# Loading q and k two tokens to a partition in the first batch of a fused attention and two-layer MLP kernel

## The chip, the cores and the metric

The kernel runs on one core of one Trainium2 chip. The metric is the device time of one execution in microseconds. Five engines each work through their own list of instructions: TensorE (PE, matmuls), VectorE (DVE), ScalarE (ACT), GpSimd (POOL) and SyncE (SP, which only issues DMAs here). They wait for each other by semaphores. PE writes to PSUM; the other engines and the 16 DMA engines move data between PSUM, the on-chip buffer (SBUF) and memory.

## The reference

```python
# q, k, v: [4, 8, 768, 64]; mem_k, mem_v: [4, 8, 8, 64]; all float32
for c in range(768 // 32):                     # chunks of 32 queries
    keys = [8 memory tokens] + tokens [32*c - 16, 32*c + 40) that exist
    scores = (q_c @ keys.T) / 8
    out_c = softmax(scores) @ values
x = out.transpose(0, 2, 1, 3).reshape(3072, 512)
h = x @ w_in                                   # [3072, 1024]
solu = h * softmax(h)
ln = (solu - mean) / sqrt(var + 1e-6) * g_ln
x2 = ln @ w_out                                # [3072, 512]
h2 = x2 @ w2_in                                # [3072, 2048]
out = (h2 * clip(h2 + 3, 0, 6) / 6) @ w2_out   # [3072, 512]
```

## The kernel before, in words

Attention runs in tiles of 96 queries, eight tiles to a batch and four batches. A tile needs its 96 query tokens and a window of 120 key tokens and 8 memory tokens, 128 in all. q and k are loaded with a token to a partition: `q_in` is [96 tokens, 2 slots, 8 heads, 64], so that one contiguous piece of memory is 64 float32, 256 bytes. The window of keys goes in as four pieces of rows (`window_pieces`: 56, 8, 24 and 32 rows), since the eight memory tokens sit in rows 56 to 63, in the middle of the window; each piece is one DMA (`load_rows`). Two slots take even and odd tiles.

Scores need q and k with the head dimension on partitions. PE turns them: `turn` does four transposes of two heads each against the identity matrix `ident`, into one PSUM bank; ACT copies the bank out (`copy_q`, which also scales, and `copy_k`). Then for a tile n: `scores` on PE, the maximum on DVE (`max_half`), the exponentials on ACT (`exp_half`, eight instructions to a tile), the division on DVE (`scale_half`), the transpose of the probabilities on PE (`turn_half`), the copy on ACT (`copy_half`), and the product with v on PE (`attend`). Scores of tile n+1 wait until the exponentials of tile n have been read out of their banks.

The first batch (`first_batch` in each engine's section) is written out by hand as a list for each engine. In it, the hidden layer of the MLP (`hidden_part`, float32r matmuls in three passes of high and low parts) is woven between the attention steps, and `keep_busy` puts matmuls with no use for their result where PE would stand idle. Four tiles of the last batch are turned ahead in the first one (`turn_ahead_q`, `turn_ahead_k`, loaded into `q_raw` and `k_raw`), copied by ACT and kept in memory. So the first batch has 24 turns: q and k of eight tiles and of four tiles ahead.

DMAs of q, k and v are issued by SP in a hand-written order; ACT issues part of k of tile 0. POOL requests the MLP's weights (`load_weights`), rounds them to their high part (`high_weights`) and computes some of the low parts; DVE computes the low parts of `w_in`. POOL's first request waits for q of tile 0:

```python
            pool.wait_ge(fixed_ready, HALF_READY)
            pool.wait_ge(q_in_here[0], 16)
```

After the first batch come three batches driven by loops, and then the second MLP (lines 1147 and 1408), in which neither q nor k occurs.

Of the kernel before, what the change touches and what calls it, by code (L numbers as in the profile page):

```python
# [18 lines left out]
def attention_solu_hardswish(  # L19
# [58 lines left out]
    VFIRST = 2  # L78
    AHEAD = 4
    PIECES = 4  # L80
    MEM = slice(56, 64)
# [7 lines left out]
    with ExitStack() as ctx:  # L89
# [4 lines left out]
        def at(name, kb, shape, dt):  # L94
            return nc.alloc_sbuf_tensor_at(name, shape, dt, offset=base + int(kb * KB))
# [96 lines left out]
        def sem(name):  # L192
            return ctx.enter_context(nc.semaphore(name))
# [29 lines left out]
        scores_done = sem("scores_done")  # L223
        score_cleared = sem("score_cleared")
        score_edged = sem("score_edged")
# [133 lines left out]

        IDENT_READY, THREE_READY, HALF_READY = 2, 3, 4  # L360


# [3 lines left out]
        def ahead_tile(e):  # L366
            return TILES - AHEAD + e

        def raw_count(e):
            return 16 * (PIECES * (e // 2 + 1) + e // 2 + 2)  # L370

# [5 lines left out]
        def k_loads(n):  # L377
            if is_ahead(n):
                return 1
            return PIECES if is_joined(n) else window_loads(n // TILES, n % TILES)  # L380

# [43 lines left out]
        def load_memory(queue, dst, mem, here, b, t):  # L425
            queue.dma_start(dst[MEM, t % 2], mem[b].rearrange("h s d -> s h d")).then_inc(here[t % 2], 16)

        def load_before_start(queue, dst, src, here):
            queue.dma_start(dst[0:LEFT, 0], src[0, :, 0:LEFT, :].rearrange("h s d -> s h d")).then_inc(here[0], 16)
# [29 lines left out]
        def _(sp):  # L459
# [18 lines left out]
            def load_k(b, t):  # L478
                n = TILES * b + t
                if n >= 2 and is_ahead(n - 2):  # L480
                    sp.wait_ge(scores_done, 2 * n - 2)
                elif n >= 2:
                    sp.wait_ge(qk_turned, 2 * n - 2)
                if is_ahead(n):
                    sp.dma_start(k_back[t % 2][:, :, :], k_dram[n - NA + AHEAD]).then_inc(k_in_here[t % 2], 16)
                    return
                if is_joined(n):
                    load_rows(sp, k_in, k, k_in_here, b, t, gap=CHUNK)
                    return
                load_window(sp, k_in, k, mem_k, k_in_here, b, t)  # L490

            def load_ahead_q(e):
                t = ahead_tile(e)
                sp.wait_ge(w_lo_done, 2)
                if e >= 2:
                    sp.wait_ge(ahead_turned, 2 * e - 3)
                sp.dma_start(q_raw[:, e % 2], q[B - 1, :, TQ * t:TQ * (t + 1), :].rearrange("h s d -> s h d")
                             ).then_inc(raw_here[e % 2], 16)

            def load_ahead_k(e):  # L500
                sp.wait_ge(w_lo_done, 2)
                if e >= 2:
                    sp.wait_ge(ahead_turned, 2 * e - 2)
                load_rows(sp, k_raw, k, raw_here, B - 1, ahead_tile(e))
                if e < 2:
                    load_memory(sp, k_raw, mem_k, raw_here, B - 1, e)

# [180 lines left out]
        def _(pool):  # L688
# [60 lines left out]
            pool.wait_ge(fixed_ready, HALF_READY)  # L749
            pool.wait_ge(q_in_here[0], 16)  # L750

# [235 lines left out]
        def _(pe):  # L987
            def turn(ps, src, width, turned=qk_turned):
# [5 lines left out]
                last.then_inc(turned, 1)  # L994

            def turn_q(t, ps):
                pe.wait_ge(q_in_here[t % 2], 16 * (t // 2 + 1))
                turn(ps, q_in[:, t % 2], TQ)

            def turn_k(t, ps):  # L1000
                pe.wait_ge(k_in_here[t % 2], kv_here(0, t))
                turn(ps, k_in[:, t % 2], NK)
# [24 lines left out]
            def scores(n, very_first):  # L1027
# [7 lines left out]
                if very_first:  # L1035
                    pe.wait_ge(score_cleared, 2)
                else:
                    pe.wait_ge(sexp_done, 2 * n)
# [399 lines left out]
        @block.scalar  # L1438
        def _(act):
            def copy_q(n, ps):  # L1440
                act.wait_ge(qk_turned, 2 * n + 1)
                nc.scalar.mul(q_t[:, :, :], ps[0][:, 0:KD * TQ], SCALE).then_inc(qk_copied, 1)

            def copy_k(n, ps):
                act.wait_ge(qk_turned, 2 * n + 2)
                if not is_joined(n):
                    nc.scalar.copy(k_t[0][:, :, :], ps[1][:, 0:KD * NK]).then_inc(qk_copied, 1)
                    return
# [9 lines left out]
            def copy_ahead_q(e):  # L1458
                act.wait_ge(ahead_turned, 2 * e + 1)
                nc.scalar.mul(q_ahead[:, e], ahead_ps[:, 0:KD * TQ], SCALE).then_inc(ahead_copied, 1)  # L1460

            def copy_ahead_k(e):
                act.wait_ge(ahead_turned, 2 * e + 2)
                nc.scalar.copy(k_ahead[e][:, :, :], ahead_ps[:, 0:KD * NK]).then_inc(ahead_copied, 1)

# [102 lines left out]
            def first_batch():  # L1568
                load_rows(act, k_in, k, k_in_here, 0, 0, (0, 1))
                load_memory(act, k_in, mem_k, k_in_here, 0, 0)  # L1570
                load_before_start(act, k_in, k, k_in_here)
                act.wait_ge(fixed_ready, THREE_READY)
# [196 lines left out]
        def _(dve):  # L1769
# [3 lines left out]
            def clear_scores():  # L1773
                for half in range(2):
                    nc.vector.memset(score_ps[:, HB * half:HB * (half + 1), :], MASKED).then_inc(score_cleared, 1)

# [242 lines left out]
            def batch(b, last=False, start=0):  # L2019
                for kk in range(start, TILES):  # L2020
# [190 lines left out]
```

## Time and profile before

| | us |
|---|---|
| median of 3 runs | 902.49 |
| lowest and highest | 900.86, 902.79 |
| profiled execution, whole time | 903.32 |
| its span, first to last instruction | 901.5 |
| PE busy in it | 876.4 (97%) |
| DVE, ACT, POOL busy | 646.7, 460.5, 263.8 |

A busy share is an average over stages that have different limits. The chain of waits is the chain of work that ended last, followed back from the last instruction, and shows which engine set the time at each point. In a timeline row the bracket says how long the engine was idle before the row and what ended the wait. An ordinary float32 matmul is recorded as two instructions, a transpose as one. PE rows are pipelined: the duration of a merged row ends with the tail of its last matmul, so the distance to the next row's start, or the duration in the chain, tells what a group costs.

### The profile page before, as it was taken

What the parts mean: (1) busy time and instruction counts of PE and PEld (TensorE: products, weight loads), DVE (VectorE), ACT (ScalarE), POOL (GpSimd) and SP (SyncE); (2) the same over time, 40 slices, a digit from 0 to 9 for tenths busy, and PEclk for the clock granted to TensorE, in tenths of its full rate; (3) what the DMA queues carried; (4) which work ended last, traced back from release to release, by engine and by line L of the source; (5) the groups of instructions that cost most, each with busy time, mean ns of one, the idle gap of its engine ahead of it and who ended that gap; (6) DMA issues with size and microseconds to landing.
All of it is one profiled execution on the core that took longest, in us unless ns stands there. A gap on an engine that the chain in (4) does not pass through costs nothing.

```text
span 901.5 us, 18748 instructions
## 1 busy us (share of the span) xinstructions
PE 876.4 (97%) x7170; PEld 792.1 (88%) x7170; DVE 646.7 (72%) x1054; ACT 460.5 (51%) x1129; POOL 263.8 (29%) x308
## 2 busy tenths in 40 slices
PE   6899999999999999999999999999999999999998
PEld 5778988898888989899888888888799999999998
DVE  4768768787666778857685545554898887979784
ACT  5667555656565554537674555545754333333331
POOL 2474355465241453550122333223510000000000
PEclk8999999999999999999999999999999999999999
DMA  9965265554644474477733333333996434354341
GB/s 194 192 147 159 73 181 162 178 173 135 176 131 133 121 231 149 155 262 286 268 114 138 129 118 129 136 140 109 352 371 237 151 102 157 96 162 140 118 141 47
DMA packets 143496, 148.56 MB, mean 165 GB/s; under 512 B 91194, under 2 KB 102970, under 8 KB 142394
## 3 DMA queue, kind: packets, MB, share of 16 engines
q1 hardware_dynamic: 130272, 102.12, 37.3%
q0 software_dynamic: 7920, 38.94, 12.5%
q10 hardware_dynamic: 5226, 6.44, 2.2%
q8 instruction: 52, 0.85, 0.4%
q14 instruction: 26, 0.21, 0.1%
HBM read 89.92 MB, written 57.54 MB: 164 GB/s over the span
## 4 chain that ended last, share of the span: by engine, by line
PE 83%; DMA 5%; DVE 5%; ACT 3%; POOL 2%; issue 1%; SPq 1%; ACTq 0%; POOLq 0%; DVEq 0%
PE banks L1408 25%; PE banks L1147 25%; PE banks L1099 20%; PE banks L1114 3%; PE banks L1073 3%; PE banks L1044 2%; PE banks L991 2%; PE banks L1052 2%; PE banks L1090 2%; ACT prob L1497 1%; DMA xs_raw<-x_scratch 1%; POOL x_mix L897 1%; DMA x_mix<-x_scratch 1%; DMA x_mix_scratch<-x_mix 1%; DVE prob L1806 1%
## 5 line engine op out<-in xcount | busy, mean ns | idle before, releaser
L1408 PE MATMUL banks<-vs,gs 128*128 128x256 f32 x2016 | 242.8, 283 | 0.9 <-DMA vs<-v_split_scratch 0.8
L1408 PEld LDWEIGHTS banks<-vs,gs 128*128 128x128 f32 x2016 | 242.2, 192 | 1.6 <-DVE gs L1771 1.1
L1147 PE MATMUL banks<-xs,ws 128*128 128x512 f32 x1008 | 230.6, 390 | 0.5 <-ACT part L1550 0.2
L1147 PEld LDWEIGHTS banks<-xs,ws 128*128 128x128 f32 x1008 | 188.2, 188 | 41.6 <-issue 1.9
L1728 ACT CAST gs<-gs_raw 128x1792 fp32r<-128x1792 f32 x48 | 81.4, 1697 | 124.0 <-DVE gs_raw L2104 124.0
L1099 PE MATMUL banks<-y_t,w_out 128*128 128x384 f32 x768 | 141.1, 338 | 0.0
L1099 PEld LDWEIGHTS banks<-y_t,w_out 128*128 128x128 f32 x768 | 133.1, 188 | 0.8
L1099 PE MATMUL banks<-w_in,x_t 128*128 128x512 f32 x480 | 114.8, 395 | 1.1 <-DVE solu L1853 1.1
L1099 PEld LDWEIGHTS banks<-w_in,x_t 128*128 128x128 f32 x480 | 88.7, 188 | 19.9 <-DVE solu L1853 1.3
L2104 DVE TENSOR_TENSOR gs_raw<-gs_raw 128x256 f32<-128x256 f32 x192 | 82.2, 429 | 31.8 <-DMA gs_raw<-g_scratch 26.7
L1771 DVE TENSOR_TENSOR gs<-gs_raw,gs 128x1792 fp32r<-128x1792 f32 (+2 forms) x50 | 97.5, 1953 | 0.0
L1566 ACT ACTIVATE relu<-part,small 128x512 f32<-128x512 f32 x72 | 52.2, 724 | 86.1 <-DVE part L1895 86.0
L1497 ACT ACTIVATE prob<-banks,small 96x128 f32<-96x128 f32 x256 | 89.6, 370 | 9.3 <-DVE small L1786 9.3
L1904 DVE SCALAR_TENSOR_TENSOR part<-relu,part 128x512 f32<-128x512 f32 x72 | 53.7, 745 | 44.4 <-ACT relu L1566 44.4
L1895 DVE TENSOR_TENSOR part<-part,banks 128x512 f32<-128x512 f32 x72 | 49.4, 686 | 43.4 <-PE banks L1147 43.1
L1806 DVE TENSOR_TENSOR prob<-prob,small 96x512 f32<-96x512 f32 x64 | 56.3, 879 | 1.9
L941 POOL TENSOR_TENSOR ws<-ws_raw,ws 128x256 fp32r<-128x256 f32 x42 | 34.6, 835 | 74.1 <-ACT ws L1529 74.1
L1472 ACT COPY prob_t<-banks 128x384 f32<-128x384 f32 x64 | 28.3, 482 | 53.3 <-PE banks L1052 49.4
L1497 ACT ACTIVATION_READ_ACCUMULATOR prob<-banks,small 96x1 f32 x256 | 53.6, 209 | 0.0
L1839 DVE TENSOR_REDUCE small<-banks 128x1 f32<-128x1024 f32 x24 | 29.3, 1221 | 26.2 <-PE banks L1099 18.0
L1550 ACT COPY part<-banks 128x512 f32<-128x512 f32 x72 | 41.7, 579 | 12.1 <-PE banks L1147 11.0
L1786 DVE TENSOR_REDUCE small<-banks 96x4 f32<-96x512 f32 x64 | 42.1, 681 | 7.6 <-PE banks L1044 6.4
(104 smaller groups left out, 1012.7 us busy)
## 6 DMA issues: line engine op xcount, KB each, us to landing
g_scratch<-part SPq DMA_DIRECT2D x96, 256.0 KB, 2.0
gs_raw<-g_scratch SPq DMA_DIRECT2D x45, 512.0 KB, 4.0
x_scratch<-x_out ACTq DMA_DIRECT2D x32, 192.0 KB, 3.8
out_dram<-o_stage SPq DMA_DIRECT2D x11, 512.0 KB, 5.7
q_in<-in_q_dram SPq DMA_DIRECT2D x28, 192.0 KB, 3.0
v_split_scratch<-v_split POOLq DMA_DIRECT2D x3, 1792.0 KB, 7.6
ws<-w_split_scratch SPq DMA_DIRECT2D x21, 256.0 KB, 6.2
vs<-v_split_scratch SPq DMA_DIRECT2D x3, 1792.0 KB, 10.2
```

The lines of the kernel that those rows point to most:

```text
L1099: mm = pe.matmul(psum, stationary(a, kc), moving(m, kc), start=(x == 0), stop=(x == len(passes) - 1))
L1147: mm = pe.matmul(ps, ws[:, W_OF[i], a, kc, :], xs[g][X_OF[i]][:, m, kc, :], start=(fresh and x == 0), stop=(x == len(passes) - 1), skip_gr ...
L1408: mm = pe.matmul(m_ps[i][:, s, :], gs[x][:, a, G_OF[i], s * P:(s + 1) * P], vs[p][:, m, V_OF[i], :], start=(p == 0 and s == 0 and y == 0), ...
L1497: last = nc.scalar.activation(prob[n % 2][:, h, :], score_ps[:, h, :], ACT.Exp, bias=smax[:, h:h + 1], accum_out=ssum[:, h:h + 1])
L1566: nc.scalar.activation(relu[r][:, :], src, ACT.Relu, bias=three).then_inc(relu_done[kind], 1)
L1728: nc.scalar.copy(gs[n % NGS][:, HI, :, :], gs_raw[n % NGS][:, :, :]).then_inc(gs_hi_done, 1)
L1771: return nc.vector.tensor_tensor(dst, src, hi.bitcast(F32), ALU.subtract)
L1786: nc.vector.tensor_reduce(smax[:, hs], score_ps[:, hs, :], AX_X, ALU.max, negate=True).then_inc(smax_done, 1)
L1806: nc.vector.tensor_tensor(prob[n % 2][:, hs, :], prob[n % 2][:, hs, :], srec[:, hs].unsqueeze(2).broadcast_to([TQ, HB, NK]), ALU.mult).the ...
L1895: nc.vector.tensor_tensor(part[e][:, :], part[e][:, :], ps, ALU.add).then_inc(sum_done[kind], 1)
L1904: nc.vector.scalar_tensor_tensor(out=part[e][:, :], in0=relu[r][:, :], scalar=6.0, in1=acc_ps[g] if kind == 21 else part[e][:, :], op0=ALU ...
L2104: nc.vector.tensor_tensor(gs_raw[x][:, to, :], gs_raw[x][:, a, :], gs_raw[x][:, b, :], op).then_inc(gt_done, 1)
```

## The change

For tiles 0 to 5 of the first batch, and for the four tiles turned ahead, q and k are loaded with two neighbouring tokens to a partition: a contiguous piece is 128 float32, 512 bytes. q takes 48 partitions, the key window 64 (the pieces before and behind the memory tokens are one DMA each, and the memory tokens one). Even tiles use partitions 0 to 63, odd ones 64 to 127, of `q_two` and `k_two`, which lie where `q_in` and `k_in` lie. The loads of q and k of tile 6 therefore wait until those of tile 5 have been turned.

A turn is now `turn_pairs`: for each of eight heads and each of two tokens a matmul of its own with 64 output partitions, against a slice of the identity (`q_order`), or for k against a matrix `order` that also puts the key rows where the scores want them. DVE builds `order` ahead of its first work with eight small copies. ACT's copies out of PSUM read with a stride that puts the two tokens of a pair side by side. POOL's wait for q of tile 0 is gone. The semaphore `score_cleared` becomes `fixed_by_dve`. Tiles 6 and 7 and all later batches are as before.

```diff
+    PAIRED = 6
+        q_two = at("q_two", 136, [P, H, 2, D], F32)
+        k_two = at("k_two", 140, [P, H, 2, D], F32)
+        order = at("order", 162.5, [P, NK // 2], F32)
-        q_raw = at("q_raw", 184, [TQ, 2, H, D], F32)
-        k_raw = at("k_raw", 188, [P, 2, H, D], F32)
+        q_raw = at("q_raw", 184, [P, H, 2, D], F32)
+        k_raw = at("k_raw", 188, [P, H, 2, D], F32)
...
+        def half_of(ap, s, pairs):
+            return ap[P // 2 * s + pairs.start:P // 2 * s + pairs.stop]
+
+        def load_pairs(queue, dst, src, here, s, at_pair):
+            pairs = slice(at_pair, at_pair + src.shape[1] // 2)
+            queue.dma_start(half_of(dst, s, pairs).rearrange("p h j d -> p h (j d)"),
+                            src.rearrange("h (p j) d -> p h (j d)", j=2)).then_inc(here[s], 16)
+
+        def load_key_pairs(queue, dst, here, b, t, pieces=(0, 1)):
+            first = TQ * t - LEFT
+            for x in pieces:
+                lo, hi = (max(0, -first), 56) if x == 0 else (56, min(WIN, S - first))
+                load_pairs(queue, dst, k[b, :, first + lo:first + hi, :], here, t % 2, (lo if x == 0 else 64) // 2)
...
+                if n < PAIRED:
+                    load_pairs(sp, q_two, q[b, :, TQ * t:TQ * (t + 1), :], q_in_here, t % 2, 0)
+                    return
+                if n == PAIRED:
+                    sp.wait_ge(qk_turned, 2 * n - 1)
...
             def first_batch():
                 load_q(0, 0)
-                load_rows(sp, k_in, k, k_in_here, 0, 0, (2, 3))
+                load_key_pairs(sp, k_two, k_in_here, 0, 0, (1,))
...
             pool.wait_ge(fixed_ready, HALF_READY)
-            pool.wait_ge(q_in_here[0], 16)
...
+            def turn_pairs(ps, src, s, moving, turned=qk_turned):
+                width = moving.shape[1]
+                for h in range(H):
+                    rows = slice(D * (h % 2), D * (h % 2 + 1))
+                    for j in range(2):
+                        x = 2 * (h // 2) + j
+                        last = pe.matmul(ps[rows, x * width:(x + 1) * width],
+                                         half_of(src, s, slice(0, width))[:, h, j, :], moving,
+                                         start=True, stop=True, skip_group_check=True)
+                last.then_inc(turned, 1)
...
-                turn(ahead_ps, q_raw[:, e % 2], TQ, ahead_turned)
+                turn_pairs(ahead_ps, q_raw, e % 2, q_order(e % 2), ahead_turned)
...
-                turn(ahead_ps, k_raw[:, e % 2], NK, ahead_turned)
+                turn_pairs(ahead_ps, k_raw, e % 2, k_order(e % 2), ahead_turned)
...
+                if n < PAIRED:
+                    nc.scalar.mul(split_pairs(q_t[:, :, :]), turned_pairs(ps[0], TQ), SCALE).then_inc(qk_copied, 1)
+                    return
...
+            def order_keys():
+                dve.wait_ge(fixed_ready, IDENT_READY)
+                for s in range(2):
+                    left = P // 2 * s
+                    for to, of, cols in ((0, 0, 32), (32, 36, 12), (44, 32, 4), (48, 48, 16)):
+                        rows = slice(left, left + P // 2)
+                        last = nc.vector.tensor_copy(order[rows, to:to + cols], ident[rows, left + of:left + of + cols])
+                last.then_inc(fixed_by_dve, 1)
+
+            order_keys()
             clear_scores()
```

PE, the start of the program. `ident` rows on L1175 (L1240 after) are `keep_busy`, L991 is `turn`, L1044 (L1109) the scores. Before:

```order
L1175 MATMUL banks<-ident 128x128 x8
L991 MATMUL banks<-ident,q_in 128x96 x4
L991 MATMUL banks<-ident,k_in 128x128 x4
L991 MATMUL banks<-ident,q_in 128x96 x4
L1044 MATMUL banks<-k_t_58,q_t 32x64 x4
```

And now:

```order
L1240 MATMUL banks<-ident 128x128 x8
L1042 MATMUL banks<-ident,q_two 64x48 x16
L1042 MATMUL banks<-order,k_two 64x64 x16
L1042 MATMUL banks<-ident,q_two 64x48 x16
L1109 MATMUL banks<-k_t_58,q_t 32x64 x4
```

Nothing has changed its place on PE; each group of four transposes has become sixteen matmuls of half the width and half the height.

SP, the start of the program: the requests for q and k of tile 0, q and k of tile 1 and q of tile 2. Before:

```order
L475 DMA q_in<-in_q_dram 96x8x64
L422 DMA k_in<-in_k_dram 24x8x64
L422 DMA k_in<-in_k_dram 32x8x64
L475 DMA q_in<-in_q_dram 96x8x64
L422 DMA k_in<-in_k_dram 56x8x64
L422 DMA k_in<-in_k_dram 8x8x64
L422 DMA k_in<-in_k_dram 24x8x64
L422 DMA k_in<-in_k_dram 32x8x64
L426 DMA k_in<-in_mem_k_dram 8x8x64
L475 DMA q_in<-in_q_dram 96x8x64
```

And now:

```order
L442 DMA q_two<-in_q_dram 48x8x128
L442 DMA k_two<-in_k_dram 32x8x128
L442 DMA q_two<-in_q_dram 48x8x128
L442 DMA k_two<-in_k_dram 28x8x128
L442 DMA k_two<-in_k_dram 32x8x128
L442 DMA k_two<-in_mem_k_dram 4x8x128
L442 DMA q_two<-in_q_dram 48x8x128
```

Seven requests stand where ten stood, and the pieces are twice as long and half as many.

## Rows read from the trace of the kernel before

**Rows 1.** The page: busy us of each engine (share of the span).
```profile
PE 876.4 (97%) x7170; PEld 792.1 (88%) x7170; DVE 646.7 (72%) x1054; ACT 460.5 (51%) x1129; POOL 263.8 (29%) x308
```

**Rows 2.** The chain of waits, 0 to 31 us: start, duration, what.
```profile
2.08 4.31 DMA k_in<-in_k_dram
...
9.72 2.78 ACT prob L1497 x16
...
16.74 2.89 ACT prob L1497 x16
...
21.69 0.85 PE banks L991 x4
...
30.91 4.16 PE banks L1114 x18
```

**Rows 3.** The chain of waits, 57 to 87 us: turns of k and q, scores, attention.
```profile
57.48 0.44 PE banks L991 x4
...
59.30 0.33 PE banks L991 x4
...
84.96 0.67 PE banks L1044 x46
85.63 0.88 PE banks L1073 x16
```

**Rows 4.** Timeline of PE: start, duration, instructions, idle before.
```profile
1.53 3.78 PE L1175 MATMUL banks<-ident 128*128 128x128 f32 x16 [1.53 <-POOL small L748]
5.11 0.81 PE L991 MATMUL banks<-ident,q_in 96*128 96x96 f32 x4
6.44 0.66 PE L991 MATMUL banks<-ident,k_in 128*128 128x128 f32 x4 [0.52 <-DMA k_in<-in_k_dram]
...
7.77 0.74 PE L1044 MATMUL banks<-k_t,q_t 64*32 64x64 f32 x48 [0.34 <-ACT k_t L1447]
...
8.93 1.06 PE L1175 MATMUL banks<-ident 128*128 128x128 f32 x8
12.63 1.10 PE L1044 MATMUL banks<-k_t,q_t 64*32 64x64 f32 x48 [2.65 <-ACT prob L1497]
...
15.26 0.96 PE L991 MATMUL banks<-ident,k_in 128*128 128x128 f32 x4
```

**Rows 5.** The same timeline, 39 to 80 us: where PE waited.
```profile
39.23 0.52 PE L1052 MATMUL banks<-ident,prob 96*128 96x96 f32 x4 [0.35 <-DVE prob L1806]
...
42.11 5.71 PE L1114 MATMUL banks<-w_in,x_t 128*128 128x512 f32 x24 [0.19 <-DVE x_t L1771]
...
51.85 0.52 PE L1052 MATMUL banks<-ident,prob 96*128 96x96 f32 x4 [1.78 <-DVE prob L1806]
...
68.03 2.30 PE L1114 MATMUL banks<-w_in,x_t 128*128 128x512 f32 x9 [0.79 <-DVE x_t L1771]
...
79.15 0.52 PE L991 MATMUL banks<-ident,q_in 96*128 96x96 f32 x4 [0.95 <-DVE y_t L1771]
```

**Rows 6.** Busy time by stretch: PE, PEld, DVE, ACT, POOL, granted clock, DMA.
```profile
13.00:14.00 1.00, 1.00 (x44) 0.83 (x32) 0.17 (x1) 0.00 (x0) 0.00 (x0) 0.50 1.16 211
...
20.00:21.00 1.00, 1.00 (x49) 0.83 (x38) 0.65 (x4) 0.00 (x0) 0.00 (x0) 0.50 1.20 306
...
54.00:55.00 1.00, 1.00 (x9) 0.86 (x5) 1.00 (x3) 0.75 (x5) 0.06 (x1) 0.50 0.73 169
```

**Rows 7.** DMA queues, 0 to 5 us, then 5 to 10 us: packets, MB, share.
```profile
q1 hardware_dynamic: 1892, 0.47, 48.6%
...
q0 software_dynamic: 144, 0.52, 32.7%
```

**Rows 8.** Timeline of all engines, 0 to 12 us: DVE, POOL and ACT.
```profile
0.91 1.02 DVE L1775 MEMSET banks<- 96x512 f32 x2 [0.91 <-PEq L2199]
...
5.35 0.72 POOL L698 DMA_DIRECT2D w_first<-in_moe_w_in_dram  x1 [3.79 <-DMA q_in<-in_q_dram]
...
11.14 0.17 DVE L1796 TENSOR_SCALAR small<-small 96x4 f32<-96x4 f32 x1 [0.87 <-ACT prob L1497]
```

More of the change, by code:

```diff
@@ L360, in attention_solu_hardswish @@
         IDENT_READY, THREE_READY, HALF_READY = 2, 3, 4
+        ORDER_READY, SCORES_CLEARED = 1, 3
         def is_ahead(n):
@@ L369, in raw_count @@
         def raw_count(e):
[L370 removed]
+            return 16 * (3 * (e // 2 + 1) + 1)
         def is_joined(n):
@@ L379, in k_loads @@
                 return 1
+            if n < PAIRED:
+                return 2 + (1 if n < 2 else 0) + (1 if n == 0 else 0)
+            if n < PAIRED + 2:
+                return PIECES + 1
             return PIECES if is_joined(n) else window_loads(n // TILES, n % TILES)
@@ L426, in load_memory, with load_memory_pairs @@
             queue.dma_start(dst[MEM, t % 2], mem[b].rearrange("h s d -> s h d")).then_inc(here[t % 2], 16)
+        def half_of(ap, s, pairs):
[9 more added lines that the diff above has]
+                load_pairs(queue, dst, k[b, :, first + lo:first + hi, :], here, t % 2, (lo if x == 0 else 64) // 2)
+        def load_memory_pairs(queue, dst, here, b, s):
+            load_pairs(queue, dst, mem_k[b], here, s, MEM.start // 2)
         def load_before_start(queue, dst, src, here):
@@ L486, in load_k @@
                     return
+                if n < PAIRED:
+                    load_key_pairs(sp, k_two, k_in_here, b, t)
+                    if t == 1:
+                        load_memory_pairs(sp, k_two, k_in_here, b, t)
+                    return
+                if n == PAIRED:
+                    sp.wait_ge(qk_turned, 2 * n)
+                if n < PAIRED + 2:
+                    load_rows(sp, k_in, k, k_in_here, b, t)
+                    load_memory(sp, k_in, mem_k, k_in_here, b, t)
+                    return
                 if is_joined(n):
@@ L994, in turn, with q_order, k_order @@
                 last.then_inc(turned, 1)
+            def turn_pairs(ps, src, s, moving, turned=qk_turned):
[8 more added lines that the diff above has]
+                last.then_inc(turned, 1)
+            def q_order(s):
+                return ident[P // 2 * s:P // 2 * s + TQ // 2, P // 2 * s:P // 2 * s + TQ // 2]
+            def k_order(s):
+                return order[P // 2 * s:P // 2 * (s + 1), :]
             def turn_q(t, ps):
                 pe.wait_ge(q_in_here[t % 2], 16 * (t // 2 + 1))
-                turn(ps, q_in[:, t % 2], TQ)
+                if t < PAIRED:
+                    turn_pairs(ps, q_two, t % 2, q_order(t % 2))
+                else:
+                    turn(ps, q_in[:, t % 2], TQ)
             def turn_k(t, ps):
-                pe.wait_ge(k_in_here[t % 2], kv_here(0, t))
-                turn(ps, k_in[:, t % 2], NK)
+                if t == 0:
+                    pe.wait_ge(fixed_by_dve, ORDER_READY)
+                pe.wait_ge(k_in_here[t % 2], k_in_count(t))
+                if t < PAIRED:
+                    turn_pairs(ps, k_two, t % 2, k_order(t % 2))
+                else:
+                    turn(ps, k_in[:, t % 2], NK)
             def turn_ahead_q(e):
                 pe.wait_ge(raw_here[e % 2], raw_count(e))
-                turn(ahead_ps, q_raw[:, e % 2], TQ, ahead_turned)
+                turn_pairs(ahead_ps, q_raw, e % 2, q_order(e % 2), ahead_turned)
             def turn_ahead_k(e):
-                turn(ahead_ps, k_raw[:, e % 2], NK, ahead_turned)
+                turn_pairs(ahead_ps, k_raw, e % 2, k_order(e % 2), ahead_turned)
             def turn_qk(b, t, i, u):
@@ L1445, in copy_k @@
                 act.wait_ge(qk_turned, 2 * n + 2)
+                if n < PAIRED:
+                    nc.scalar.copy(split_pairs(k_t[0][:, :, :]), turned_pairs(ps[1], NK)).then_inc(qk_copied, 1)
+                    return
                 if not is_joined(n):
@@ L1459, in copy_ahead_q @@
                 act.wait_ge(ahead_turned, 2 * e + 1)
-                nc.scalar.mul(q_ahead[:, e], ahead_ps[:, 0:KD * TQ], SCALE).then_inc(ahead_copied, 1)
+                nc.scalar.mul(split_pairs(q_ahead[:, e]), turned_pairs(ahead_ps, TQ), SCALE).then_inc(ahead_copied, 1)
             def copy_ahead_k(e):
                 act.wait_ge(ahead_turned, 2 * e + 2)
-                nc.scalar.copy(k_ahead[e][:, :, :], ahead_ps[:, 0:KD * NK]).then_inc(ahead_copied, 1)
+                nc.scalar.copy(split_pairs(k_ahead[e][:, :, :]), turned_pairs(ahead_ps, NK)).then_inc(ahead_copied, 1)
             def copy_qk(n):
@@ L1774, in clear_scores @@
                 for half in range(2):
-                    nc.vector.memset(score_ps[:, HB * half:HB * (half + 1), :], MASKED).then_inc(score_cleared, 1)
+                    nc.vector.memset(score_ps[:, HB * half:HB * (half + 1), :], MASKED).then_inc(fixed_by_dve, 1)
             def max_half(n, half):
```

23 lines of the change are left out of this document (14 added, 9 removed).

## The prediction

> **What bounds the kernel now.** I read the page first: PE is busy for 97% of the span [rows 1], so what makes PE slower costs time unless it falls into one of PE's waits. The change touches only the first 80 us or so, so the next view is the chain of waits there. It begins with the DMA of k of tile 0, which ends at 6.39 (2.08 and 4.31) [rows 2]. From there to about 31 us it is a relay between PE and ACT: turn, copy, scores, 2.8 us of exponentials, again scores and turn, again exponentials. PE is idle in part of that, but each turn of tiles 0 to 3 stands on the relay, as the reader sees by the turn of k of tile 3 in the chain itself [rows 2]. From 30.91 on the chain is mostly PE's own work. The timeline of PE gives its waits there: 0.35, 0.19, 1.78, 0.79 and 0.95 us [rows 5]. That is all the cover there is. Only the first DMA stands on the chain before 31 us; later q, k and w_in are there when wanted.
>
> The clock matters too. In the rows by stretch PE was granted 0.50 of its clock, the 1.2 GHz level, around 13, 20 and 54 us [rows 6], each time after a wait: of 2.65 us, of about the length of the exponentials at 16.74 (2.89), and of 1.78 us [rows 2, 4, 5], and 2.4 GHz otherwise. The first matmuls from 1.53 on took 236 ns each and those at 8.93 took 133 [rows 4], so the start too ran at about half speed.
>
> **What a turn costs.** At full clock four transposes take 0.33 us for q and 0.44 for k [rows 3]. The new turn is 16 real float32 matmuls, 32 recorded instructions, with 64 output partitions, alternating between two halves of the columns of the array. That form is not in the trace; three rows bound it.
> - Attention: eight matmuls of 96 columns, also 64 outputs and two halves, 0.88 us [rows 3]. q's turn moves the same 768 columns (16 x 48), so 0.88; k's 16 x 64 = 1024 columns, so 1.17.
> - From below, the scores: 46 to 48 instructions in 0.67 us, 14 ns each [rows 3], in six different parts of the array. 32 x 14 = 0.45 us for each turn, which is 0.12 and 0.01 more than now.
> - From above, no overlap at all: `keep_busy` takes 1.06 us for four matmuls of 128 columns [rows 4], 2.07 ns a column; 768 columns are 1.59 us, 1024 are 2.12, which is 1.26 and 1.68 more than now.
>
> The attention row is nearest in form: 1.59 us of columns went through in 0.88, so its two halves overlap nearly fully. But a turn has twice as many weight loads, and heads come in runs of two in one half. I take 0.90 for q and 1.20 for k, that is 0.57 and 0.76 more than now.
>
> In both forms the weights of one turn all sit in the same rows of the array. The Trainium skill says (TensorE: Matmul & The Clock Gate, Part 3: Packing small matmuls — row/col tiling) that a weight load runs beside a matmul in flight only where the row group is another one. By that rule the turns would be nearer to the case without overlap. The attention row, where all rows are used and the overlap is still there, speaks against it; the result of the rule is the first rival.
>
> **The sum, first stage (0 to 31 us).**
> - Tile 0: PE is in `keep_busy` until about 4.9 (the transposes' first row is 5.11 [rows 4]), so q, landed or not, is not turned earlier. At first it runs at the low clock: 0.90 becomes about 1.4, to 6.3. k follows to 7.5, against 7.11 before (6.44 and 0.66): +0.4. The earlier landing of k is eaten by this.
> - q of tile 1 is now in front of the scores: 7.5 + 0.9 = 8.4 against 7.77 [rows 4]: in sum +0.6. k of tile 1: +0.76, in sum +1.4 at the first exponentials.
> - q and k of tile 2 follow the wait of 2.65 us at the low clock [rows 4, 6]. The low stretch of 12.8 to 16 covers scores and both turns before; now q's turn takes 1.8 us in it instead of 0.66 or so, and k's falls mostly behind it: scores to 15.1, q to 17.0, `keep_busy`, k to 18.9, against 16.24 (15.26 and about 0.96). In sum +2.7.
> - Tile 3: q is beside exponentials. k is on the chain: +0.3 to +1.5 if the clock falls again as at 20 us, about -0.3 if it doesn't, since PE's wait is now shorter. I take +0.5. Sum of the stage: **+3.2**.
>
> **Second stage (31 to 80 us), PE bound.** Twelve turns: q and k of tiles 4 and 5, and the eight ahead.
> - Up to 42.11: three of q and two of k, 3 x 0.57 + 2 x 0.76 = 3.2, less the waits of 0.35 and 0.19: +2.7.
> - k of tile 5 (0.76) falls ahead of the wait of 1.78 us for DVE, which is behind the hidden layer before it, and is hidden. q ahead behind it: +0.57.
> - Two of q and two of k up to 68.03: 2.66, less 0.79: +1.9. The last k ahead (0.76) falls before the wait of 0.95: nothing.
> - The wait before 51.85 shrinks to about 1.0. If the clock then doesn't fall at 54 us [rows 6], some 1.5 us come back; at even odds -0.8. Sum: **+4.3**, by 5.1 less 0.8.
>
> **What I cost at nothing.** The eight copies of `order` on DVE wait for `ident`, then take at most 8 x 0.17 = 1.4 us by the row of a small DVE instruction, and the clearing of the scores 1.02 behind them [rows 8]: done by about 4.3, wanted for k at 6.3 and the scores at 8.4. ACT's copies move as many elements as before but read PSUM with a stride; no row shows such a read. 0 is the one bound; twice the time of a copy the other, which on the five or six copies of the relay would be some 3 us. I take 0, since the number of elements is what all ACT copies here scale with. On SP, q and k of tile 6 wait for the turns of tile 5. k of tile 6 stands behind v of tile 5, which waits for an attention that PE does after that turn anyway; q is wanted only behind the 24 matmuls that start at 42.11. Fewer requests are queued, and nothing waits for them.
>
> **DMA and the earlier w_in.** The 1892 packets of 256 bytes up to 5 us took 48.6% of 16 engines, 20.5 ns each; w_in's 144 packets took 32.7%, 182 ns each [rows 7]. An engine has up to 136 packets of tile 0 before and 72 now. At 20.5 ns k would land some 1.3 us sooner; at 41 ns, in proportion to bytes, no sooner. w_in's request went out at 5.35 [rows 8] and would now go at about 1.55; its eight packets to an engine can hold k up by 8 x 182 = 1.5 us. So k lands between 5.1 and 7.9, against 6.3 where PE is ready for it: 0 to +1.6, most likely 0. w_in earlier helps nobody: PE never waits for the weights.
>
> The Trainium skill (DMA: Bandwidth & Descriptors, Specifications) gives 512 bytes as the least size at the full rate, with a read-modify-write below it. By that rule k would land early and the sum stands; with bytes alone deciding, it grows by up to 1.6.
>
> **Result.** +3.2 and +4.3 make +7.5 us on the profiled 903.3, which is 910.8. That execution was 0.8 above the median of 902.5, so the median comes to **910.0**.
>
> **Rivals.**
> 1. *No overlap in the turns.* Each costs 1.26 or 1.68 more. For: runs of two heads' matmuls in the same half, and one row group. Against: the attention row. First stage: k0 +2, q1 +1.2, k1 +1.7, q2 and k2 +4.5, k3 +1.7, in sum 11; second: 3 x 1.26 + 2 x 1.68 - 0.54 = 6.6, 1.3, 2 x 1.26 + 2 x 1.68 - 0.79 = 5.1 and 0.7 beyond the last wait, in sum 13.7. About 927. Half way there is 918. The rule on weight loads named above points here. Chance 0.13.
> 2. *Not slower: the turns go at the scores' pace, and denser matmuls keep the clock up.* Turns at 0.45 us cost near nothing, k lands 0.8 us earlier to effect, and the three low stretches go, each worth about 1.6 us on the chain (scores 1.10 for 0.74, two turns at twice their time). It ends at 902.5 - 0.8 - 4.7 = 897. The point from which it decides is a pair of turns under about 1.2 us together, with the clock up. For: PE's waits do shrink. Against: PE is still idle 2.5 us during the first exponentials, and only two parts of the array can overlap, not six. Chance 0.12.
> 3. *No change.* The turns are at 0.6 to 0.7 us and one or two low stretches go, so that both cancel: 902 to 904. Chance 0.10.
>
> The forecast itself, with turns between 0.8 and 1.1 for q and the clock falling or not, spans 905 to 915 and has the remaining 0.65. The range that should hold the time 8 times in 10 is 902.8 to 919: it takes in the half-way case of rival 1 and reaches to rival 3. A measurement of this kernel tells a change only beyond about 0.2%, 1.8 us. Faster by more than that 0.12, within it 0.10, slower 0.78.
>
> **What the profile would show.** Right: two new PE groups of 320 records each (10 turns x 32), with some 0.9 and 1.2 us to a turn at full clock; the first exponentials start near 11.1 instead of 9.72, the hidden layer near 34, and from the start of the second batch everything is late by the same 7 to 8 us, to the end. The waits of 0.35 and 0.79 us are gone and that of 1.78 is about 1.0. Wrong: a turn of k under 0.7 us; no low clock between 10 and 25 us; ACT copies out of a turn longer than those of before; a k of tile 0 that lands after 7; or a difference that arises behind 80 us, for which nothing here gives a reason.

## The result, and the profile after

The changed kernel takes 918.92 us (median, 917.63 to 920.13) against 901.67 (898.53 to 902.79) in the same comparison: a ratio of 1.0197, 95% interval 1.0165 to 1.0228. The prediction had 910.0, slower, and a range up to 919. Sign and place were right. The size was not: 7.5 us were forecast, and the medians lie 17.3 apart. The time is also just inside the range and near the 918 of the half-way case of rival 1, but that is luck: the turns were not what that case takes them to be, as shown below. The profiled executions, 918.12 and 903.32, lie 14.8 apart, and so do their spans, 916.3 and 901.5. The other 2.5 us come from which executions were profiled: the one of before is 1.7 above its median, the one of after 0.8 below.

The page after, which answers to [rows 1], and two of its 40-slice rows (the granted clock, in tenths, is the second):

```profile
PE 896.1 (98%) x7730; PEld 809.8 (88%) x7730; DVE 644.3 (70%) x1062; ACT 460.8 (50%) x1129; POOL 263.5 (29%) x308
...
PE   7899999999999999999999999999999999999998
...
PEclk6699999999999999999999999999999999999999
```

PE is busy for 20 us more, and in the first 46 us the clock was granted at 0.6 in the mean. The chain of waits at the start (start, duration, what), which answers to [rows 2]:

```profile
1.70 7.80 DMA q_two<-in_q_dram
9.50 0.14 issue
9.64 1.95 PE banks L1042 x32
11.59 1.02 PE banks L1109 x48
12.61 1.97 PE banks L1042 x32
...
15.19 2.78 ACT prob L1574 x16
...
19.20 1.91 PE banks L1042 x32
...
22.26 1.97 PE banks L1042 x32
...
29.68 1.96 PE banks L1042 x32
31.64 2.00 PE banks L1240 x8
...
43.42 4.16 PE banks L1179 x18
...
49.33 1.10 PE banks L1042 x32
...
71.77 1.13 PE banks L1042 x32
```

L1042 is the new turn, L1109 the scores, L1240 `keep_busy`, L1179 the hidden layer. Two things are to be seen. The chain no longer begins with k of tile 0 but with q of tile 1, which lands 7.8 us after its request. And from 9.6 to 31 us a turn of either kind takes 1.9 to 2.0 us, while behind 49 us it takes 1.10 (q) or 1.13 (k). The same instructions take nearly twice the time: the clock is at its low level. (The two turns of tile 0, ahead of the chain, ran at full clock: they start at 5.33 and 6.67 and are recorded with 1.17 us each.) The wait for q of tile 1 in the timeline of PE:

```profile
9.64 1.95 PE L1042 MATMUL banks<-ident,q_two 48*64 48x48 f32 x32 [1.79 <-DMA q_two<-in_q_dram]
```

Busy time by stretch (PE, PEld, DVE, ACT, POOL, granted clock, DMA) of after:

```profile
10.00:20.00 10.00, 8.46 (x182) 7.64 (x180) 2.64 (x9) 3.85 (x18) 5.34 (x8) 0.50 1.01 210
20.00:30.00 10.00, 9.20 (x153) 8.01 (x151) 5.27 (x13) 4.50 (x20) 3.62 (x5) 0.50 0.73 137
```

and of before:

```profile
20.00:30.00 10.00, 8.20 (x148) 7.41 (x140) 7.37 (x13) 5.73 (x23) 4.06 (x4) 0.86 0.98 197
```

PE was busier after and had the lower clock. The hidden layer starts at 43.20 instead of 30.70, 12.5 us late, where 3.2 were forecast. The second layer's first matmuls start at 97.33 instead of 79.87, 17.5 late, so the second stage cost 5.0 us; 4.3 were forecast. Behind that, 1.9 us come back near 121 us: before has a wait of 1.23 us for the probabilities there and a low stretch behind it; after waits 0.87 us at that place, and its clock stays up. This is the timeline of PE of before:

```profile
120.78 0.52 PE L1052 MATMUL banks<-ident,prob 96*128 96x96 f32 x4 [1.23 <-DVE prob L1806]
121.23 0.76 PE L1044 MATMUL banks<-k_t,q_t 64*32 64x64 f32 x48
121.92 1.55 PE L1073 MATMUL banks<-prob_t,v_in 128*64 128x96 f32 x16
```

A wait of 0.8 us for a DMA in the last layer, at 690.75, is also gone. 12.5 + 5.0 - 1.9 - 0.8 = 14.8.

The 12.5 us are all found in the two chains. The first scores start 3.75 late (11.52 against 7.77). Behind them, the four turns on the chain cost 4.8 more: 1.97 + 1.91 + 1.97 + 1.96, against 0.60 + 0.83 + 0.77 + 0.85 before. The other PE pieces, which the change does not touch, cost 4.0 more, since they ran at the low clock: scores, transposes of probabilities, the two attentions (1.49 and 1.55 against 0.83 and 0.88), and three runs of `keep_busy`, one of them alone 2.00 against 1.08.

Taken the other way, by what a turn costs at full clock (1.10 and 1.13), the 12.5 us are an estimated 1.8 for the wait, 2.5 for the turns' own price (1.1 ahead of the first scores, 1.4 behind them) and 8.2 for the low clock (0.85, 3.35 and 4.0). This is one execution. In run 10, which is the same kernel, the hidden layer starts at 40.59, so 9.9 us late. That execution isn't shorter in the end (919.12 against 918.12): at 423.05 its PE had waited 2.76 us for DVE, and the clock was low behind that.

### The profile page after: what moved, and what is told of

It is laid out like the page before. It is cut to its first block, busy times and chain, and to the rows that moved or that the text cites. A ratio compares the mean times of both kernels' runs of the same rounds, so it can differ in the third digit from the quotient of the medians.

```text
span 916.3 us, 19860 instructions
## 1 busy us (share of the span) xinstructions
PE 896.1 (98%) x7730; PEld 809.8 (88%) x7730; DVE 644.3 (70%) x1062; ACT 460.8 (50%) x1129; POOL 263.5 (29%) x308
## 4 chain that ended last, share of the span: by engine, by line
PE 85%; DMA 5%; DVE 3%; ACT 2%; POOL 1%; issue 1%; SPq 1%; ACTq 0%; POOLq 0%; DVEq 0%
PE banks L1473 25%; PE banks L1212 24%; PE banks L1164 20%; PE banks L1138 3%; PE banks L1179 2%; PE banks L1042 2%; PE banks L1109 2%; PE banks L1117 2%; PE banks L1155 2%; PE banks L1031 1%; DMA xs_raw<-x_scratch 1%; ACT prob L1574 1%; DMA x_mix<-x_scratch 1%; POOL x_mix L937 1%; DMA x_mix_scratch<-x_mix 1%
```

## The experiments

Every run is compared with the kernel before, timed beside it on the same chip: 901.17 us for runs 1 to 4, 902.80 for runs 5 and 10 to 12, 901.98 for runs 6 to 9, 901.78 for runs 13 and 14. "Hidden layer" is the start of its first matmul in the profiled execution.

**1. POOL's wait put back in the changed kernel.**

```diff
             pool.wait_ge(fixed_ready, HALF_READY)
+            pool.wait_ge(q_in_here[0], 16)
```

> The changed kernel with POOL's wait for q of tile 0 put back, nothing else. Theory A (the early request of w_in stands in front of q of tile 1, PE waits for that q, the clock falls and stays at 1.2 GHz for some 26 us): q of tile 1 is there when wanted, the first scores start by 8.6 instead of 11.5, the low clock is down to a few us, and the time is about 909 to 911, which is what the prediction's sum gives. Theory B (the small matmuls of the turns keep PE at the low clock, whatever comes first): the low clock still lasts 20 us or more and the time stays at 915 or above.

Measured: 915.95 us against 901.17, ratio 1.0158 (1.0105 to 1.0212); hidden layer at 36.59. q of tile 1 is there (its turn starts at 7.76), as theory A has it, but the time is 5 us above what A gives. It is B's time, but the low clock lasts from about 17 to 30 us in this trace, which is less than B's 20 us. Neither theory holds as written here: something beside the late DMA costs most of the time. Run 11 is the same kernel again, and both of B's signs are in it.

**2. The early request alone, in the kernel before.**

```diff
             pool.wait_ge(fixed_ready, HALF_READY)
-            pool.wait_ge(q_in_here[0], 16)
```

> The kernel before with only POOL's wait for q of tile 0 taken out; loads and turns as before. Theory A: q and k of tile 1, 256-byte packets still, come behind w_in, PE waits 2 us or more ahead of the first scores, the clock falls there, and the time is 905 to 910. Theory B: the transposes cost little, the low stretches stay as short as before and the time is within 1.5 us of before (900 to 904).

Measured: 904.76, ratio 1.0044 (1.0025 to 1.0063); hidden layer at 33.45. Timeline of PE:

```profile
9.18 0.52 PE L990 MATMUL banks<-ident,q_in 96*128 96x96 f32 x4 [2.44 <-DMA q_in<-in_q_dram]
```

The early request delays q of tile 1 here too, by 2.44 us of PE's time, and costs 3.6 us by the medians, just under A's range. This was the part of theory A that held.

**3. Cheap turns in the changed kernel.** The sixteen matmuls become eight transposes; q and k are laid out otherwise, so that the output is another.

```diff
-                    rows = slice(D * (h % 2), D * (h % 2 + 1))
-                    for j in range(2):
-                        x = 2 * (h // 2) + j
-                        last = pe.matmul(ps[rows, x * width:(x + 1) * width],
-                                         half_of(src, s, slice(0, width))[:, h, j, :], moving,
-                                         start=True, stop=True, skip_group_check=True)
+                    last = pe.transpose(ps[:, h * width:(h + 1) * width],
+                                        half_of(src, s, slice(0, width))[:, h].rearrange("p j d -> p (j d)"),
+                                        ident[P // 2 * s:P // 2 * s + width, P // 2 * s:P // 2 * s + width])
```

> The changed kernel, but the sixteen matmuls of a turn are eight transposes of a head with both its tokens (128 columns of weights, 48 or 64 moving), which lays the turned q and k out in another way, so the output is not the reference's. Loads, copies and waits are as changed, w_in is requested early. It takes out the price of the small matmuls alone: a turn should be 0.35 to 0.5 us. Theory A: the wait for q of tile 1 stays and the clock still falls at about 9 us, so the time is 905 to 909. Theory B: it is back at before, 900 to 904.

Measured: 909.23, ratio 1.0096 (1.0065 to 1.0128); hidden layer at 36.25. A turn at full clock takes about 0.6 us, more than expected. Busy by stretch:

```profile
10.00:20.00 10.00, 8.46 (x135) 7.29 (x133) 4.90 (x12) 4.34 (x19) 5.02 (x7) 0.50 1.08 224
20.00:30.00 10.00, 8.30 (x100) 7.13 (x100) 6.14 (x11) 4.60 (x20) 3.21 (x4) 0.51 0.79 151
```

The clock stays low here as well, so theory B's return to before fails, and the turn's own price is not all. The time is just above theory A's range. A turn with 64 outputs is not needed for a long low stretch, either: these turns have 128 outputs, though over only 48 or 64 rows of the array, and the clock is at 0.50 and 0.51 for 20 us.

**4. Pairs only for the tiles ahead, POOL's wait back.** (`PAIRED = 0`, loads and turns of tiles 0 to 5 as before.)

> Only the four tiles turned ahead are loaded in pairs and turned by small matmuls; tiles 0 to 5 are as before, and POOL's wait is back. This is the second stage of the sum by itself: eight turns of 0.57 to 0.8 us more each, 5.3 us, of which some 1.5 us fall into PE's waits. Both theories: 904.5 to 906.5 where before is at 901.7, with the first 31 us as before (the hidden layer starts at 30.7).

Measured: 908.60, ratio 1.0080 (1.0046 to 1.0114). The first 31 us are as before (hidden layer at 30.84). The cost is above the expectation: at 53 to 59 us the clock fell, the turn of q ahead there took 1.94 and not 1.17, and the second layer starts 7.0 us late.

**5. Its complement: pairs only for tiles 0 to 5, POOL's wait back.**

> The complement of the run with only the tiles ahead in pairs: here only tiles 0 to 5 are loaded and turned in pairs, the tiles ahead are as before, and POOL's wait is back. If the costs add up (wait-back version +5.9 us at the start of the hidden layer and about +5 in the second stage), this one has the hidden layer at about 36.6 and little more behind it, and is 6 to 9 us over before: 907 to 910.

Measured: 909.02 against 902.80, ratio 1.0067 (1.0044 to 1.0090). The two parts, 1.0080 and 1.0067, add up to the two together (run 11: 1.0147). The time is as expected, but the expectation of 36.6 for the hidden layer missed: it starts at 40.17. Here the trace shows the clock falling with hardly a wait ahead of it. Busy by stretch of this run:

```profile
5.00:9.00 4.00, 3.73 (x126) 3.36 (x130) 0.00 (x0) 1.08 (x2) 0.72 (x1) 0.95 0.96 198
9.00:10.00 1.00, 1.00 (x46) 0.83 (x33) 0.19 (x2) 0.26 (x1) 0.00 (x0) 0.50 1.29 251
10.00:20.00 10.00, 8.47 (x135) 7.60 (x133) 4.37 (x11) 4.07 (x19) 3.55 (x5) 0.50 1.10 214
```

From 5 to 9 us PE was at full clock for nearly all the time (0.95 granted) and idle only 0.27 us; it did q and k of tile 0, q of tile 1 and scores. Then the clock fell and stayed low until about 32.5 us, and again from about 36 to 39.

**6 to 8. More `keep_busy`.** Eight more behind the turn of k of tile 1, eight ahead of the scores of tile 2, five ahead of tile 4's second half; in run 7 also seven ahead of the turn of q of tile 1. PE's wait for the copy of the first tile ahead moves up with the five.

```diff
                 turn_k(1, early_ps[1])
-                keep_busy(4)
+                keep_busy(12)
...
                 turn_q(3, early_ps[0])
+                keep_busy(8)
                 scores(2, False)
...
+                pe.wait_ge(ahead_copied, 2)
+                keep_busy(5)
                 pe.wait_ge(qk_copied, 12)
                 turn_half(4, 1)
-                pe.wait_ge(ahead_copied, 2)
```

Run 6, in the changed kernel with POOL's wait back:

> The changed kernel with POOL's wait back, and with more keep_busy matmuls where PE waits: 8 more behind the turn of k of tile 1, 8 ahead of the scores of tile 2, 5 ahead of the second half of tile 4's probabilities. They fill idle time and add under 0.3 us of work on the chain. Theory C (the long low stretch, 18 to 29 us in the version with the wait back, is what the first stage costs beyond the turns themselves): with PE kept busy the clock stays at 2.4 GHz, the hidden layer starts at 33 to 34 instead of 36.6, and the time falls by 2.5 to 4 us against the same kernel without them (916 in the last comparison, so 912 to 913.5). Theory D (the stretch costs nothing, the relay is bound by the exponentials): no change, within 1 us.

Measured: 914.84 against 901.98, ratio 1.0126 (1.0085 to 1.0167). Timeline of PE:

```profile
11.28 2.02 PE L1043 MATMUL banks<-order,k_two 64*64 64x64 f32 x32
13.23 4.58 PE L1241 MATMUL banks<-ident 128*128 128x128 f32 x24
17.75 0.74 PE L1110 MATMUL banks<-k_t,q_t 64*32 64x64 f32 x48
18.42 1.17 PE L1043 MATMUL banks<-ident,q_two 48*64 48x48 f32 x32
```

PE had done turns and scores at the low level without a wait since 1.53, 2.0 us to a turn. Behind the long run of full-size matmuls the same turn takes 1.17. From there to the hidden layer it is 19.8 us (17.75 to 37.51). In run 11, whose relay ran at the low clock nearly throughout, that section takes 23.6 (16.85 to 40.48), and before 18.1. So the low clock is worth about 3.9 us of it. Run 8, which has the same `keep_busy` and the old turns, takes 16.9 (13.90 to 30.83), so the turns are worth 2.9. The total did not fall by as much as theory C has: the hidden layer is at 37.5 and not 33 to 34, since up to 17 us the clock was low. By the times alone this run is not told apart from runs 1 and 11, which are the same kernel without the addition (ratios 1.0158 and 1.0147); the traces show the gain, the medians only hint at it.

Run 7, in the changed kernel as it is:

> The changed kernel as it is (early request of w_in), with the same keep_busy matmuls and 7 more ahead of the turn of q of tile 1, where PE waits 1.79 us for its DMA. Theory C: the wait for q of tile 1 stays (9.5 us) but the clock does not fall at 9 us; the hidden layer starts at 36 to 37.5 instead of 43.2 and the time falls from 919 to 912 to 914. Theory D: 917 or more.

Measured: 914.67, ratio 1.0123 (1.0082 to 1.0163), where the changed kernel had 1.0197 (1.0165 to 1.0228). It lies just above theory C's range and well under D's. The intervals are barely apart, and run 10, the changed kernel again, has 1.0143 to 1.0195, which overlaps; by the medians the gain is 3.8 to 4.3 us. The hidden layer is at 40.38, so the gain before it is smaller than C has.

Run 8, in the kernel before:

> The kernel before with the keep_busy matmuls of f1 and nothing else: an attempt at a version faster than both. Theory C: the three low stretches at 13, 20 and 54 us go, the prediction took each at 1.6 us; the time falls by 2 to 4.5 us, to 897 to 899.5. Theory D: no change or slightly slower, 901 to 903.

Measured: 899.39 against 901.98, ratio 0.9960 (0.9939 to 0.9982). It is faster than both kernels, within what theory C gives. The waits at 13.90 and 19.56 stay in part, but turns and scores behind them run at full clock:

```profile
13.90 0.71 PE L1044 MATMUL banks<-k_t,q_t 64*32 64x64 f32 x48 [0.79 <-ACT prob L1499]
14.55 0.55 PE L991 MATMUL banks<-ident,q_in 96*128 96x96 f32 x4
```

The row of before at the same place is 1.10 us with an idle time of 2.65 [rows 4].

**9. The order of the sixteen matmuls.** Wait back; the two halves of the array's columns alternate with every matmul.

```diff
-                for h in range(H):
-                    rows = slice(D * (h % 2), D * (h % 2 + 1))
+                for c in range(H // 2):
                     for j in range(2):
...
+                        for h in (2 * c, 2 * c + 1):
...
```

> The changed kernel with POOL's wait back, and with the sixteen matmuls of a turn in another order: the two halves of the array's columns alternate with each matmul (heads inside, the token of the pair outside) instead of every second one. If runs of two in one half are what keeps a turn of q at 1.10 us where attention takes 0.81 to 0.88 for the same columns, a turn falls to about 0.9 (q) and 1.1 (k), and the time by 2 to 4 us against the version with the wait back. If the 32 weight loads of 64 columns set the pace (34 ns each in q and k alike), the turns stay at 1.10 and 1.13 and the time at that version's.

Measured: 917.26, ratio 1.0160 (1.0117 to 1.0203), the same as without it. From start to the next row's start a turn of q takes 1.06 us (46.35 to 47.41) where it took 1.10: runs of two in one half cost almost nothing.

**10 and 11. The changed kernel and the wait-back version again, on one chip.**

> The changed kernel again, on the same chip as the next run, to compare the two directly. Theory A and C together (the early request of w_in costs by the late q of tile 1 and by the low clock that follows): 2.5 to 5 us above the wait-back version. In the traces it was 6.6 us at the start of the hidden layer and 3.5 at the end.

> The changed kernel with POOL's wait back, again: 913 to 917, and 2.5 to 5 us under the changed kernel. If it is within 1 us of it, the early request of w_in costs nothing by the end, whatever the first 43 us show.

Measured: 918.49 against 916.13, with before at 902.80; ratios 1.0169 (1.0143 to 1.0195) and 1.0147 (1.0120 to 1.0173). Set against each other, six times each, they lie 2.2 us apart in the mean (95% interval 0.6 to 3.8), so inside the changed kernel the early request costs something, though less exactly known than the 17.3 us of the whole. Run 11 has what theory B asks for: at 915 or above, with turns of 1.98 to 2.03 us up to 30 us, although PE doesn't wait for q of tile 1. In these two traces the second layer starts at 94.81 and 94.60. How long PE waits for q of tile 1 varies: 1.79 us in the first trace, 0.44 in run 10.

**12. The faster version with 6 more ahead of the attention of tile 1.**

```diff
-                keep_busy(2)
+                keep_busy(8)
                 attend(0, 1, False)
```

> The kernel before with the keep_busy matmuls that gave 0.4% less time, and 6 more ahead of the attention of tile 1, where PE waited 2.06 us and the clock then fell for the scores of tile 3. Theory C: that low stretch goes too, 1.5 us less than the version without them, so 897 to 898.5 against 901.5 to 902. If the clock is not what costs there: as that version, 899 to 900.

Measured: 900.09 against 902.80, ratio 0.9972 (0.9952 to 0.9992). It is faster than before again, but not told apart from run 8. Its trace has no low clock from 5 to 60 us (hidden layer at 28.42, against 30.83 in run 8); the 1.5 us more that theory C has do not show in the median.

**13 and 14. Is it the form of the matmuls?** What was open: PE's waits, or the form of the turns' matmuls. Run 13 gives `keep_busy` in the kernel before the form of the turns, for about the same time; run 14 leaves it out.

```diff
-                for _ in range(times):
-                    pe.matmul(banks[:, 7, 0:P], ident[:, :], ident[:, :], start=True, stop=True)
+                for x in range(4 * times):
+                    half = slice(D * (x % 2), D * (x % 2 + 1))
+                    pe.matmul(banks[half, 7, 0:D], ident[0:D, 0:D], ident[0:D, 0:D],
+                              start=True, stop=True, skip_group_check=True)
```

> The kernel before, with its keep_busy matmuls in another form and about the same time: for each matmul of 128 x 128 against 128 columns, four of 64 x 64 against 64 columns, alternating between two halves of the array's columns, which is the form of the turns of the changed kernel. Theory E (matmuls of that form do not bring the clock up, nor hold it up, even where PE is busy): the clock is at the low level through most of the first 30 us, scores take 1.09 us and not 0.67 nearly throughout, the hidden layer starts at 33 to 36 instead of 30.7, and the time is 904 to 908. Theory F (the form does not matter, busy is busy; the changed kernel's long low stretch came from its waits): as before, within 1 us of 902.

Measured: 908.44 against 901.78, ratio 1.0076 (1.0049 to 1.0102); hidden layer at 35.70. Busy by stretch, then timeline of PE:

```profile
20.00:30.00 10.00, 9.12 (x134) 7.74 (x136) 6.48 (x11) 4.05 (x16) 4.59 (x6) 0.50 0.80 177
30.00:40.00 10.00, 9.69 (x118) 8.14 (x115) 6.22 (x11) 4.77 (x23) 3.29 (x4) 0.50 0.79 189
```

```profile
34.08 1.09 PE L1044 MATMUL banks<-k_t,q_t 64*32 64x64 f32 x48
```

Nothing but the form of the filling matmuls is changed, and the clock is at 0.50 for two stretches in which PE was busy for over 90%; before had 0.86 and 1.00 there, with less. The scores that started at 29.69 and took 0.74 us start at 34.08 and take 1.09. (From 35.70 on, the second stretch holds full-size matmuls of the hidden layer, and the clock came up at about 40 us.) Theory E holds, F falls; the time is just above E's range.

> The kernel before with keep_busy left out altogether, as the control to the last run. Theory E: the clock is as low as with the small form, but some time of the matmuls themselves is saved on the chain; the hidden layer starts at 32 to 35, the time is 903 to 906. Theory F: the clock is lower here than with the small form, since PE idles more, and this one is the slower of the two.

Measured: 902.64, ratio 1.0018 (0.9994 to 1.0043); hidden layer at 31.39. Scores take 1.09 or 1.10 us up to 30 us here too. The last of them in the relay:

```profile
29.77 1.09 PE L1044 MATMUL banks<-k_t,q_t 64*32 64x64 f32 x48
```

So the clock is low through the relay, but there are no filling matmuls to stretch. Small filling matmuls are therefore worse than none, by 0.6%, which is E's order of the two and not F's. The time itself is just under E's range.

## Why the prediction was right and wrong

**Right: the direction and what bounds the kernel.** The turns were read as PE's work on a chain that PE leads, and they are. No earlier landing paid back: PE turns k of tile 0 at 6.67 us, against 6.44 before.

**Right: the price of a turn.** 0.90 and 1.20 us were taken by the attention row, 1.10 and 1.13 measured, so a pair costs 2.23 and not 2.10. The shape was off: q and k cost nearly the same although they move 768 and 1024 columns. 32 recorded instructions in 1.10 and 1.13 us are 34 and 35 ns each; something that goes by instruction, and not by columns, sets the pace, and run 9 shows that the order does not. That it is the weight loads is likely, but no run isolates them. The Trainium skill's rule that weight loads wait where the row group is the same (TensorE: Matmul & The Clock Gate, Part 3: Packing small matmuls — row/col tiling) pointed to the case without overlap, 1.59 and 2.12 us. The trace does not bear that out: 1.10 and 1.13 at full clock, in one row group. Rival 1 falls with it; its total, 927, was too high.

**Right in sum, with some luck: the second stage.** 4.3 us forecast, 5.0 measured. Of PE's waits, 0.35, 0.19 and 0.79 are gone and 1.78 became 0.88, near the forecast 1.0; the chance gain at 54 us did come (six matmuls in 1.63 where before took 2.57). The sum had counted that gain at only 0.8 of its 1.5, and had each turn of q too cheap by 0.2; these two errors partly cancel.

**Wrong: the first stage, 3.2 us forecast, 12.5 measured.** The step that failed is the one on tile 2 and, with it, tile 3: "The low stretch of 12.8 to 16 covers scores and both turns before; now q's turn takes 1.8 us in it ..., and k's falls mostly behind it". The length of a low stretch was carried over from before (3.3 us) as if it were given, and the shorter waits were even thought to avoid the next one. In the trace the clock is low from about 8 to 35.6 us, and again from 39 to 42. So five turns on the chain take 1.9 to 2.0 us and not 0.9 and 1.2, and everything else of PE in the relay takes up to twice its time, which the sum did not price at all (4.0 us). The sum treated the low clock as what follows a wait. The runs contradict that: in run 5 the clock fell and stayed low with hardly a wait ahead of it, and in run 13 small filling matmuls, with PE busy for over 90%, left it at 0.50 where full-size ones had it at 0.86 and 1.00. It rose behind long runs of full-size matmuls (4.58 us of them in run 6, 4.77 in run 7). Not every such run raised it: 2.07 us at 14.49 in the changed kernel did not, and the 3.8 us at the start did in run 1 and did not in run 11, which is the same kernel. So the form of the work decides as well as the waits. That it is the form of the turns which keeps the clock down in the changed kernel follows from runs 3, 5, 11 and 13 together, but no run isolates it, nor says which property of the form it is: run 3 fills only half of the array's rows, the turns and run 13 half of its rows and half of its columns, and run 3 has waits of 2.07, 1.54 and 1.70 us in the same stretch as well. Of the 12.5 us, the low clock is 8.2 by the estimate above, the turns' own price 2.5 and the wait 1.8.

**Wrong: "w_in's ... most likely 0".** The range of 0 to 1.6 was put on k of tile 0, and PE did wait only 0.18 us for it. But behind k stands q of tile 1, which now has to be there at 7.8 and came at 9.5. That wait of 1.79 and the low clock behind it (0.85) make 2.6 of the 3.75 us at the first scores, where 0.6 were forecast; the other 1.1 are the turns themselves. The step looked at the first transfer only and not at the queue behind it.

**The DMA part.** The bound "at 41 ns, in proportion to bytes, no sooner" is what came. In run 5, where POOL asks for w_in only behind q of tile 0, the DMA queue of SP in the first 5 us reads:

```profile
q1 hardware_dynamic: 985, 0.49, 52.0%
```

That is 0.52 x 16 x 5 us over 985 packets, 42 ns for 512 bytes, against 20.5 ns for 256 [rows 7]. Half the packets at twice the time gave nothing. The Trainium skill (DMA: Bandwidth & Descriptors, Specifications) has 512 bytes as the least size at full rate; on this pattern, heads of a [head, token, 64] array into 48 to 64 partitions, the two sizes move the same bytes in the same time.

**Rival 2** needed turns of 0.45 us and the clock up; neither came. **The copies on ACT** take 0.49 and 0.59 us with the stride, as before, and the order matrix is done in 0.82 us on DVE; both were rightly taken as nothing.

## What to carry to other kernels

Price a matmul form at both clock levels, and ask of each stage what PE will be doing in it, not only how busy it is: here PE, 85 and 92% busy, mostly with small matmuls, ran from 10 to 30 us at half clock, and small filling matmuls made a kernel slower than none. Profile more than one execution before pricing a stage: the same kernel reached its hidden layer at 43.20 and at 40.59. Where a stage is a relay with idle time on PE, fill it with full-size matmuls; that alone made the kernel before 0.3 to 0.4% faster (runs 12 and 8). And before taking a wait off a large transfer, look at every small transfer queued behind the first one, since what is late next is not what you were looking at.

## What the runs showed of the hardware

- Twice the packet size did not help DMA from 256 to 512 bytes: 20.5 and 42 ns a packet on the same 16 engines.
- 32 recorded instructions of 48 or 64 columns, 64 outputs, take 1.10 and 1.13 us at 2.4 GHz: 34 and 35 ns each, nearly whatever the columns.
- The clock can fall in the middle of work: in run 5 PE was idle for 0.27 us of the 4 us ahead of the fall.
- The granted clock in a row is 1.00 until its first recorded change, even where durations say otherwise. In run 11 every stretch of the first 60 us reads 1.00, and turns take 1.98 to 2.03 us up to 30 us. Durations of a known group decide.
- The clock behind the same work is not the same in each execution: behind 3.8 us of full-size matmuls, the turn of q of tile 0 took 1.64 us in run 1 and 1.98 in run 11, one kernel.
